# Two loads of v issued in the pair of heads that uses them instead of one pair earlier

## What was changed

In the loop over the pairs, SyncE loads v of heads 2p and 2p + 1 within pair p instead of those of heads 2p + 2 and 2p + 3, at the same two places of its program. The first pair loads none there, since heads 0 and 1 are loaded ahead of the loop; the last pair loads two. On GpSimd `split_v` of an even head is written at the head of its pair instead of the end of the pair before, which is the same order of instructions.

```diff
@@ SyncE, loop over the pairs
-                if p + 1 < NPAIR:
-                    load_v(2 * p + 2)
                 if p >= 1:
+                    load_v(2 * p)
                     inverse_rows(p - 1)
                 if p + 1 < NPAIR:
                     operand_rows(p + 1)
                 if p >= 1:
                     o_rows(2 * p - 1)
-                if p + 1 < NPAIR:
-                    load_v(2 * p + 3)
+                    load_v(2 * p + 1)
@@ GpSimd
-            split_v(0)
             for p in range(NPAIR):
+                split_v(2 * p)
                 if p + 1 < NPAIR:
                     split_qk(p + 1, 0)
                     split_qk(p + 1, 1)
...
                     split_x(p - 1)
-                if p + 1 < NPAIR:
-                    split_v(2 * p + 2)
```

## The program it belongs to

```python
mask = q_bucket[:, :, :, None] == k_bucket[:, :, None, :]
scores = scale * np.matmul(q, k.transpose(0, 1, 3, 2))
scores = np.where(mask, scores, -1000000000.0)
scores = scores - np.max(scores, axis=-1, keepdims=True)
attn = np.exp(scores)
attn = attn / (np.sum(attn, axis=-1, keepdims=True) + 1e-09)
return np.matmul(attn, v).astype(np.float32)
```

## Baseline

| what | value |
|---|---|
| device time, median of 3 (lowest to highest) | 949.38 us (948.63 to 956.27) |
| the profiled execution: time, and its span | 949.38 us, 947.6 us |
| TensorE busy, whole span | 805.6 us (85%) |
| GpSimd busy, whole span | 439.3 us (46%) |
| TensorE busy between 150 and 184 us | 31.33 of 34 us |
| DMA share between 150 and 184 us | 0.77 |
| from one `join_x` to the next (224.39 to 257.64 us) | 33.3 us |
| `split_v` on GpSimd, two instructions | 0.50 + 1.00 us, 1.6 us with the gap |
| `split_qk` on GpSimd, four instructions | 2 x (0.83 + 1.83) us |

### One profiled run, no edit

How to read it: one execution, slowest core, us unless ns; L and a number is a source line. 1 busy time by engine, 2 the same in 40 slices (tenths; PEclk the granted TensorE clock), 3 DMA queues, 4 the chain that set the end, 5 groups by cost and what they waited for, 6 DMA issues and landing times.

```text
span 947.6 us, 14641 instructions
## 1 busy us (share of the span) xinstructions
PE 805.6 (85%) x4212; PEld 694.4 (73%) x4212; DVE 721.8 (76%) x1092; ACT 642.5 (68%) x1248; POOL 439.3 (46%) x349
## 2 busy tenths in 40 slices
PE   4599889989988699999999988834999999897884
PEld 2488788878877688888888877723787777676663
DVE  1487787878875899999999997263688885995863
ACT  2387777777776777777777775142788886883871
POOL 3213453363336745545555553034357656554462
PEclk9999999999999999999999999856999999999897
DMA  6798678777751201101000310027531115114550
GB/s 143 154 215 205 151 179 209 190 176 195 184 165 51 89 1 47 43 1 55 36 1 1 120 59 0 1 78 306 206 145 43 32 36 199 49 33 176 227 196 16
DMA packets 59444, 104.52 MB, mean 110 GB/s; under 512 B 30622, under 2 KB 32894, under 8 KB 55296
## 3 DMA queue, kind: packets, MB, share of 16 engines
q1 hardware_dynamic: 53888, 92.04, 33.7%
q10 hardware_dynamic: 3024, 5.53, 2.0%
q0 software_dynamic: 2480, 6.31, 1.8%
HBM read 60.52 MB, written 13.71 MB: 78 GB/s over the span
## 4 chain that ended last, share of the span: by engine, by line
DVE 32%; PE 21%; DMA 13%; issue 11%; SPq 9%; ACT 6%; POOL 4%; ACTq 2%; DVEq 1%; POOLq 0%
DVE ha L989 6%; DVE ha L992 6%; DMA out<-yo,gi 5%; DVE ha L987 5%; DVE hp L981 4%; DMA operand<-mask 4%; DVE hp L979 3%; PE ps L1192 2%; DVE e2l L1110 2%; PE ps L1355 2%; PE ps L1357 2%; PE ps L1356 2%; SPq L445 2%; DVE y L972 2%; PE ps L1182 1%
## 5 line engine op out<-in xcount | busy, mean ns | idle before, releaser
L940 DVE TENSOR_TENSOR ptl<-ps,pth 128x512 fp32r<-128x512 f32 x144 | 99.6, 691 | 45.1 <-ACT pth L722 42.0
L722 ACT ACTIVATE pth<-ps 128x512 fp32r<-128x512 f32 x144 | 86.2, 599 | 51.4 <-PE ps L1192 50.6
L416 POOL TENSOR_TENSOR gl<-ha,gh 128x384 fp32r<-128x384 f32 x64 | 72.9, 1139 | 89.8 <-ACT gh L410 89.8
L836 ACT ACTIVATE e1h<-wraw 128x512 fp32r (+1 forms) x160 | 87.8, 620 | 36.1 <-DMA wraw<-in_moe_w 18.2
L920 DVE TENSOR_REDUCE negmax<-ps 128x1 f32<-128x768 f32 x96 | 91.4, 952 | 22.0 <-PE ps L1183 20.6
L713 ACT ACTIVATE pr<-ps,negmax 128x768 f32<-128x768 f32 x96 | 86.6, 902 | 14.0 <-DVE negmax L920 14.0
L617 POOL TENSOR_TENSOR hw<-hw,ha 128x384 f32<-128x384 f32 x64 | 68.8, 1075 | 58.2 <-ACT hw L786 57.6
L1238 PE MATMUL ps<-xh,wih 128*128 128x384 f32 x256 | 87.9, 343 | 6.3 <-DVE hp L981 5.7
L1110 DVE TENSOR_TENSOR e1l<-wraw,e1h 128x512 fp32r<-128x512 f32 x120 | 80.0, 727 | 17.4 <-ACT e1h L836 17.2
L836 ACT ACTIVATE e2h<-wraw 128x512 fp32r (+1 forms) x152 | 86.0, 625 | 10.4 <-PE ps L1357 8.8
L1192 PE MATMUL ps<-cst,pr 128*128 128x128 f32 x576 | 87.8, 273 | 1.2 <-ACT pr L713 1.2
(11 more groups left out here) (168 smaller groups left out, 2289.7 us busy)
## 6 DMA issues: line engine op xcount, KB each, us to landing
wraw<-in_moe_w SPq DMA_DIRECT2D x32, 1024.0 KB, 8.4
operand<-qk_hi SPq DMA_DIRECT2D x16, 384.0 KB, 4.8
operand<-qk_lo SPq DMA_DIRECT2D x32, 192.0 KB, 4.5
operand<-qk_hi SPq DMA_DIRECT2D x32, 192.0 KB, 4.4
operand<-mask SPq DMA_DIRECT2D x16, 384.0 KB, 6.2
routed<-blank SPq DMA_DIRECT2D x21, 257.0 KB, 4.9
xg<-routed ACTq DMA_DIRECT2D x21, 257.0 KB, 2.7
wi_raw<-in_moe_w_in SPq DMA_DIRECT2D x4, 1024.0 KB, 5.8
```

The costliest lines, as they stand in the source:

```text
L722: act.activation(pth[:, at:at + CW], ps[:, 4 + c % 2, :], ACT.Copy).then_inc(pth_done, 1)
L836: act.activation(E_HI[x][:, k, :], raw_piece(at, x, k), ACT.Copy).then_inc(e_hi[x], 1)
L940: dve.tensor_tensor(ptl[:, at:at + CW], ps[:, 4 + c % 2, :], pth[:, at:at + CW].bitcast(F32), ALU.subtract).then_inc(ptl_done, 1)
```

## Measured

Slower: a run takes 3.5% more time than it did.

| comparison | median | ratio to before, 95% interval |
|---|---|---|
| before, beside it | 952.83 us (948.63 to 958.03, 4 runs) | |
| changed | 986.38 us (982.65 to 989.18, 4 runs) | 1.0347 (1.0274 to 1.0421) |

What follows compares the result with a forecast made beforehand. It took TensorE to set the attention's pace before, at 33.3 us a pair, and a 39.8 us SyncE and GpSimd cycle after; the pairs' losses sum to about 33 us, kept to the end: 982 us, range 964 to 995.

Steps and rivals of the forecast that it cites:

- The sum: Attention stage: SyncE and GpSimd cycle between o-row issues takes 39.8 us against 33.3, 6.5 us more per pair; about 33 us.
- first affected pair: First attention pair touched by the change: it has no x to join and loses about 1 us.
- four pairs with the full cycle: Four attention pairs in which the whole SyncE and GpSimd cycle binds: they lose 6.5 us each.
- the pair without q and k loads: Attention pair in which SyncE issues no q and k loads: it loses about 4 us.
- last pair and the way to the MLP: Last attention pair: v waits behind the 2 MB of MLP weights, some 2 us more.
- GpSimd's idle time: GpSimd's 13.60 us wait for o_lo in the attention cycle: it absorbs nothing, since the new cycle passes through that wait.
- TensorE's part: Attention stage: TensorE sets the pace before the change, nearly always busy, at 33.3 us for a pair of heads.
- the long cycle: Attention ring of SyncE, transfers and GpSimd from one o-row issue to the next: 39.8 us with both v loads late.
- The other side: Attention: issues and landings shorten as the pair stretches, cycle closes within 33.3 us, about 951 us; within 1% chance 0.08.

Runs made afterwards that it cites:

- both loads off the cycles: Changed kernel with the even split_v behind split_qk and the odd v load issued ahead of the operand rows; 954.54 us, ratio 1.0017.

## Afterwards

### Why the prediction was right

The forecast was 982 us, from 964 to 995, and slower; measured were 986.38 us, with a ratio of 1.0347 (1.0274 to 1.0421) where the forecast meant 982 / 949.38 = 1.034.

**The main cause.** SyncE issues transfers in program order, GpSimd works in program order, and each waits for the other. With v loaded in its own pair, both of its transfers became links of that cycle: o rows issued, odd v issued and landed, split of v, join and split of x, next o rows and q and k loads, even v issued and landed, split of v, split of q and k, ten operand rows, o rows. The cycle outlasted the 33.3 us that a pair took before, and the pair took 39.0 us on average. With the loads just as late, and only the even v's split moved behind the split of q and k on GpSimd, the kernel took 961.06 us instead of 986.38 us. With the odd load moved ahead of the operand rows as well, 954.54 us were left, which cannot be told from the kernel before (ratio 1.0017, 0.9985 to 1.0049). So some 25 of the 33 us came from a wait for a load that blocked other work in an ordered queue, with v no earlier. The other 6.5 us went when the odd load was issued some 11 us earlier, though still within its own pair.

**The sum.** It put the cycle at 39.8 us; the pairs after took 39.0, 39.0, 40.6 and 41.0 us. By its terms, each read from when SyncE issues the o rows of the odd heads:

| term | forecast | measured |
|---|---|---|
| first affected pair | 1 us | 4.3 us (84.88 to 89.14 us) |
| four pairs with the full cycle | 26 us | 25.1 us |
| the pair without q and k loads | 4 us | 2.1 us |
| last pair and the way to the MLP | 2 us | 4.4 us |
| sum | 33 us | 35.9 us |

The first pair was sized too small, and the prediction gives no working for its 1 us: the split of q and k started there at 67.65 us before, and after the change it waited behind v until 73.43 us. Of the 4.4 us of the last row, 2.9 came ahead of the o rows of head 12 (14.5 us behind those of head 11 instead of 11.6), and 1.5 behind them, in the last pair itself, where ScalarE waits for the same 2 MB of weights until 309.36 us, hardly less than GpSimd for v (309.89 us). The first and the last term were too small by 5.7 us together, the two between too large by 2.8 us; that the sum came so near owes something to luck, while the term that carries it, four full cycles, held within 1 us.

**GpSimd's idle time.** The step that it would absorb nothing, though it was 13.60 us in a pair, held. That idle time was a wait inside the same cycle; the trace after shows the same wait, now 16 to 17 us long, ended by v instead of o_lo.

**TensorE's part.** The prediction had TensorE set the pace before, and no cycle through TensorE. In fact the kernel before already turned in such a cycle. Its chain of waits around one pair:

```profile
206.23 1.29 DMA inverse<-rt
...
223.58 6.29 DMA operand<-mask
229.91 0.44 PE ps L1182
...
239.63 1.29 DMA inverse<-rt
```

From one issue of the inverse sums to the next it is 33.4 us: through SyncE's operand and o rows, its load of v and blank rows, the landing of the mask rows, and TensorE's products of the scores, back to the sums that TensorE has to turn. TensorE was busy for 29.4 to 31.8 us of a pair and waited for the mask rows only 5.3 us in six places, so this cycle is little longer than its own work. With only the odd load late the kernel took 961.51 us, where the long cycle, 31.9 us by the sum with one load in it, would have cost nothing. The trace showed a second cycle of 36.8 us in one pair: inverse sums, operand and o rows, v load, split, the product with v, the next inverse sums. In the changed kernel the long cycle (39.0 to 41.0 us) was longer than this one and covered it, so leaving it out did no harm to the forecast.

**The other side.** It was said that issues and landings might shorten as the pair stretches, and the cycle close within 33.3 us. They hardly did: v's median landing stayed at 3.8 us, and from the end of the split of q and k to the o rows it took 10.4 us (197.35 to 207.74) and 10.9 us (237.85 to 248.70), against the 11.2 us assumed.

**Issue early, wait late.** The Trainium skill says so in "DMA: Bandwidth & Descriptors", section "Rules for kernel authors": issue the DMA early, compute, and wait for its semaphore late. The trace agrees for the change, which moved the issue and lost 33 us. The run at 954.54 us adds that the issue may be as late as this one's if the work behind its wait is not yet needed: there GpSimd waited for v 37.5 us in all between 50 and 345 us, and nothing measurable was lost.

### What to carry to other kernels

Before moving a load towards its use, don't ask only whether it lands before its consumer needs it: follow what stands behind the waiting instruction in its engine's order, and what the issuing queue had to wait for first. If the two close a ring, add up the ring with one transfer latency for each load in it, and compare it with the time that one round takes now; idle time of an engine inside the ring is no reserve. Where a late load can't be avoided, let the wait for it stand behind the work that others hang on, and its issue ahead of long runs of issues: here these two moves gave back nearly all of the 33 us.

### What the runs showed of the hardware

**The clock fell with the waits, and the loss does not come from it.** Busy times by stretch (us; then each engine's busy us and instructions, granted clock, DMA share, GB/s), one pair before and one after:

```profile
150.00:184.00 34.00, 31.33 (x204) 28.01 (x203) 26.41 (x39) 25.27 (x52) 14.63 (x12) 1.00 0.77 189
```

```profile
161.00:201.00 40.00, 33.02 (x195) 29.46 (x194) 26.17 (x39) 24.02 (x50) 14.43 (x12) 0.91 0.65 156
```

The mean granted clock went from 1.00 to 0.91, a mix of the levels of 2.4 and 1.2 GHz, with waits of 3.8 and 2.0 us in the stretch shown, the lowest; the five stretched pairs had 0.92 to 0.96. The Trainium skill, "TensorE: Matmul & The Clock Gate", section "Part 1: The HAM clock gate", says that the default state is throttled and that activity releases the throttle; the trace agrees, 0.91 beside those waits and 1.00 without them. It lengthened TensorE's busy time (33.02 us for 195 matmul records instead of 31.33 for 204), but the chain that ended last does not pass through TensorE in these pairs, so it cost nothing that the chain shows. There is a bound, too: up to shortly before the attention's end, TensorE was busy 270.5 us (first 341 us) instead of 256.2 us (first 305 us), 14.3 us more where 35.9 were lost. With the changed kernel's even v loads merely moved ahead of q and k, the clock was 0.98, TensorE was busy 5.5 us longer than before (261.6 us of the first 323), and the attention still ended 18.4 us later. With both loads off the cycles, the clock was 0.99 over the first 305 us.

**The issue of a transfer is not short.** In the changed kernel two of the ten operand rows held SyncE for 1.4 to 1.9 us each (L445) and the ten together for about 10 us of a pair, more than any landing of v (8.7 us at most). In this ring the ten issues weigh more than the two landings of v, which were 3.4 to 4.8 us each in the four full cycles.

**The later stages vary from run to run.** After the first MLP product the profiled executions took 640.8 us before, 642.1 us after the change, 631.7 us with both loads off the cycles (940.5 - 308.76, the fastest of ten executions that took 942.21 to 957.01 us) and 645.3 us with the last pair's v moved too. The changes do not touch those stages, so differences of some microseconds in the whole time mean little here, and the attention's own end is the better measure.
